# The first batch's attention in a new order of operations, and other slots for the weight splits between two MLP layers

## What was changed

In the prologue:

- Four of the five key pieces go to TensorE right after they are pooled, as matmuls with columns of the identity that put each head's keys into place (`keys_spread0`); the fifth, short piece is pooled and placed by TensorE itself from the raw rows (`keys_pool0`). GpSimd's mask step is gone for this batch. The copy out (`keys_out0`) goes in halves, and the scores and the maxima of a tile begin with the first half.
- The first query tile is loaded from ScalarE's queue at the start. Each of four value pieces is loaded by one transfer in place of two.
- The row sums of tiles 0 and 1 are folded three times on GpSimd (`row_sum0`), so that VectorE adds 9 elements in place of 72. The scaling of tile 2 moves from GpSimd to VectorE, and the scaling of the remainder columns is two operations in place of three.
- The low part of weight block 0 moves to GpSimd. ScalarE casts block 0 ahead of the third exponential, and blocks 2 and 3 behind the output of the attention.
- The filler is 22 transposes in place of 36 at the start, 4 in place of 20 at the softmax, and 20 at one place in place of 3 times 8 between the probability transposes.

At the border of the layers, the last unit takes the splits of 13 weight blocks in place of 11, and the first tile of the second layer those of 3 in place of 5; VectorE does these between `powers` and `rational` of a slot.

The diff, cut to its core:

```diff
-KV_INC = [16] * NC + [32] * KT + [48] * NR
+KV_INC = [16] * NC + [16] * KT + [48] * NR
-WREST = WDELAY + 2
+WREST = WDELAY
-BUSY_START = 36
-BUSY_SOFTMAX = 20
-BUSY_BETWEEN = 8
+BUSY_START = 22
+BUSY_SOFTMAX = 4
+BUSY_BETWEEN = 20
+    folds = [prob_t[:, i * (ROWS // 2):(i + 1) * (ROWS // 2)] for i in range(2)]
...
+    def scaled0(eng, i):
+        main, rem = main_rem(probs[i][0:AT, 0:ROWS])
+        inv = row_inv[0:AT, i, :].rearrange("p (h o) -> p h o", o=1)
+        eng.tensor_tensor(prob_s[i][0:AT, 0:H * SMAIN]..., main, inv.to_broadcast([AT, H, SMAIN]), ALU.mult)
+        for g in range(NR):
+            last = eng.tensor_tensor(turned..., four.to_broadcast([AT, 3, hh, SREM]),
+                                     inv4.to_broadcast([AT, 3, hh, SREM]), ALU.mult)
+        return last
...
 # SyncE
-                    for e in range(2):
-                        src = v_heads[one, 2 * (j - NC) + e, 0:SMAIN, :].rearrange("b s n -> (b s) n")
-                        sp.dma_start(dst[e * SMAIN:(e + 1) * SMAIN, :], src).then_inc(landed, 16)
+                    src = v_heads[one, 2 * (j - NC):2 * (j - NC) + 2, 0:SMAIN, :].rearrange("b h s n -> (b h) s n")
+                    sp.dma_start(dst, src).then_inc(landed, 16)
-                    for r in range(NAT):
+                    for r in range(1, NAT):
...
 # TensorE
+            def keys_spread0(c):
+                pe.wait_ge(kv_summed, c + 1)
+                for h in range(H):
+                    lo, hi = max(h * SP, c * P), min((h + 1) * SP, (c + 1) * P)
+                    if lo < hi:
+                        bank, rows = (bank_b, bank_a)[h // (H // 2)], slice(h % 2 * D, h % 2 * D + D)
+                        last = mm(bank[rows, lo % HALF0:lo % HALF0 + hi - lo], k_sum[:, c, :],
+                                  ident[:, lo - c * P:hi - c * P], start=True, stop=True,
+                                  tile_position=(0, h % 2 * D))
+                        if hi in (HALF0, (NC - 1) * P):
+                            last.then_inc(k0_psum, 1)
+            def keys_pool0():
+                c = NC - 1
+                pe.wait_ge(kv0_in[c], KV_INC[c])
+                for e in range(POOL):
+                    mm(bank_a[D:P, col:col + LASTROWS], kv_raw0[0:LASTROWS, c, e * D:(e + 1) * D],
+                       ident[0:LASTROWS, 0:LASTROWS], start=(e == 0), stop=(e == POOL - 1), tile_position=(0, D))
...
-            pe.wait_ge(masks_step, 6)
-            pe.wait_ge(ident3_done, 1)
-            keep_busy(BUSY_START)
+            pe.wait_ge(masks_step, 3)
+            keep_busy(BUSY_START, hid[1])
             q_transpose0(0)
+            keys_spread0(0)
+            keys_spread0(1)
+            keys_spread0(2)
+            keys_pool0()
+            keys_spread0(3)
             q_transpose0(1)
-            keys_transpose(-1)
             q_transpose0(2)
             for i in range(NAT):
                 scores(-1, 1, i)
-            keep_busy(BUSY_SOFTMAX)
-            pool_values0(0, KT, ident[:], 0)
-            pool_values0(KT, NPT, ident3[0:TR, :], KT * D)
+            keep_busy(BUSY_SOFTMAX, v_psum)
+            pool_values0(0, KT, ident[:], v_psum)
             prob_transpose0(0)
-            keep_busy(BUSY_BETWEEN)
+            pe.wait_ge(ident3_done, 1)
+            pool_values0(KT, NPT, ident3[0:TR, :], v_rem_psum)
             prob_transpose0(1)
-            keep_busy(BUSY_BETWEEN)
             prob_transpose0(2)
-            keep_busy(BUSY_BETWEEN)
+            pe.wait_ge(pt_lo_done, 1)
+            keep_busy(BUSY_BETWEEN, bank_a)
             for m in range(KT):
                 prob_v(-1, 1, m)
...
 # ScalarE
-                        if WDELAY <= f < NF - 2:
+                        if WDELAY <= f:
                             split_w_hi(NF + f - WDELAY)
...
+            act.dma_start(q_raw0[0:AT, 0, :]..., q[0, :, 0:AT, :]...).then_inc(q0_in[0], 16)
             nc.scalar.preload_act_table_set("natural_log_exp_and_others")
-            keys_out(-1)
-            for i in range(NAT):
-                att_exponent(-1, 1, i)
+            act.wait_ge(k2_zeroed, 1)
+            q_out0(0)
+            keys_out0(0)
+            keys_out0(1)
+            q_out0(2)
+            att_exponent(-1, 1, 0)
+            att_exponent(-1, 1, 1)
             split_w_hi(0)
-            values_hi(-1)
+            att_exponent(-1, 1, 2)
+            values_main_hi(-1)
             prob_hi(-1, 1, 0)
+            values_rem_hi(-1)
             prob_hi(-1, 1, 1)
             prob_hi(-1, 1, 2)
             split_w_hi(1)
-            for c in range(2, PRE_W - 1):
-                split_w_hi(c)
             for m in range(KT):
                 x_hi(-1, 1, m)
-            for t in range(LAG):
-                exponent(t, t)
-                g_hi(t, t)
+            split_w_hi(2)
+            exponent(0, 0)
+            g_hi(0, 0)
+            split_w_hi(3)
+            exponent(1, 1)
+            g_hi(1, 1)
...
 # VectorE
+                if isinstance(t, int) and ELAG <= t <= ELAG + WREST:
+                    split_w_lo(2 * NF - WREST + t - ELAG - 1)
...
-                    if last and WDELAY < f < NF - 1:
+                    if last and WDELAY < f:
                         split_w_lo(NF + f - WDELAY - 1)
...
-            for j in range(NC):
+            for j in range(NC - 1):
                 pool_piece(-1, j)
-            for i in range(NAT):
-                q_out0(i)
+            q_out0(1)
             shift_scores(-1, 1, 0)
             shift_scores(-1, 1, 1)
             normalise(-1, 1, 0)
             shift_scores(-1, 1, 2)
             normalise(-1, 1, 1)
             normalise(-1, 1, 2)
-            split_w_lo(0)
-            values_lo(-1)
+            scale_probs0(2)
             prob_lo(-1, 1, 0)
+            values_main_lo(-1)
             prob_lo(-1, 1, 1)
+            values_rem_lo(-1)
             prob_lo(-1, 1, 2)
-            split_w_lo(1)
             for m in range(KT):
                 x_lo(-1, 1, m)
+            split_w_lo(1)
...
 # GpSimd
-            keys_expand(-1)
+            row_sum0(0)
+            row_sum0(1)
+            scale_probs(-1, 1, 0)
+            scale_probs(-1, 1, 1)
+            split_w_lo0()
             pool.wait_ge(r_mask_step, 2)
-            for i in range(NAT):
-                scale_probs(-1, 1, i)
```

More of the change, by code:

```diff
@@ L73 @@
 UP_EARLY = [10, 12]
-BUSY_START = 36
-BUSY_SOFTMAX = 20
-BUSY_BETWEEN = 8
+BUSY_START = 22
+BUSY_SOFTMAX = 4
+BUSY_BETWEEN = 20
 PRE_W = 5
+HALF0 = ROWS // 2
 def build(nc, q, k, v, w1_in, w1_out, w2_in, w2_out, coef_a, coef_b, out):
@@ L194, in build @@
     q0_bank = (hid[1], acc[0], acc[2])
-    v_psum = hid[0]
+    v_psum, v_rem_psum = hid[0], hid[1]
     def v_pooled(b):
         if pro(b):
-            t = v_psum[:, 0:NPT * D].rearrange("p (c d) -> p c d", c=NPT)
-            return t[:, 0:KT, :], t[:, KT:NPT, :]
+            return (v_psum[:, 0:KT * D].rearrange("p (c d) -> p c d", c=KT),
+                    v_rem_psum[:, 0:NR * D].rearrange("p (c d) -> p c d", c=NR))
         return v_sum[:, 0:KT, :], v_sum[:, KT:NPT, :]
@@ L227, in build @@
     k2_done = sem("k2_done")
+    k2_zeroed = sem("k2_zeroed")
+    k0_psum = sem("k0_psum")
+    k2_half = sem("k2_half")
+    q0_done = [sem(f"q0_done{i}") for i in range(NAT)]
+    scores_half = sem("scores_half")
+    sum0_done = sem("sum0_done")
+    prob0_done = [sem(f"prob0_done{i}") for i in range(NAT)]
+    v0_hi_done = sem("v0_hi_done")
+    v0_lo_done = sem("v0_lo_done")
+    w_lo0_done = sem("w_lo0_done")
     v_hi_done = sem("v_hi_done")
@@ L305, in hid_b @@
         return hid[(f + (3 if isinstance(t, int) and t > LAST else 2)) % 4]
+    def scaled0(eng, i):
+        main, rem = main_rem(probs[i][0:AT, 0:ROWS])
+        inv = row_inv[0:AT, i, :].rearrange("p (h o) -> p h o", o=1)
+        eng.tensor_tensor(prob_s[i][0:AT, 0:H * SMAIN].rearrange("p (h s) -> p h s", h=H),
+                          main, inv.to_broadcast([AT, H, SMAIN]), ALU.mult)
+        hh = H // NR
+        for g in range(NR):
+            turned = prob_s[i][0:AT, H * SMAIN + g * AT:H * SMAIN + (g + 1) * AT]
+            four = rem[:, hh * g:hh * (g + 1), :].rearrange("p (o h) s -> p o h s", o=1)
+            inv4 = row_inv[0:AT, i, hh * g:hh * (g + 1)].rearrange("p (c h o) -> p c h o", c=1, o=1)
+            last = eng.tensor_tensor(turned.rearrange("p (c h s) -> p c h s", c=3, s=SREM),
+                                     four.to_broadcast([AT, 3, hh, SREM]),
+                                     inv4.to_broadcast([AT, 3, hh, SREM]), ALU.mult)
+        return last
     block = nc.Block()
@@ L411, in unit @@
                         if c == 0:
-                            sp.wait_ge(qt_done, b * 6 + (3 * half + 6))
+                            sp.wait_ge(qt_done, b * 6 + (3 * half + 3))
                             sp.sem_inc(sp_waited, 1)
@@ L483, in keys_transpose @@
             def keys_transpose(b):
-                pe.wait_ge(k_exp_done, b + 2)
```

(167 more changed lines are left out.)

2 lines of the change are left out of this document (added).

## What the kernel has to compute

```python
def _attn_ref(q, k, v):                      # (8, 8, 576, 64) each
    k_p = k.reshape(B, H, S // 8, 8, D).mean(axis=3)     # 72 pooled rows per head
    v_p = v.reshape(B, H, S // 8, 8, D).mean(axis=3)
    scores = (1 / sqrt(D)) * q @ k_p.T
    attn = exp(scores - max(scores))
    attn = attn / (sum(attn) + 1e-09)
    return attn @ v_p

x = attn_out as (4608 tokens, 512)
h = x @ w1_in;  g = where(h > 0, h, exp(min(h, 0)) - 1);  x2 = g @ w1_out     # 512 -> 2048 -> 512
h = x2 @ w2_in; P = a0 + a1*h + a2*h^2 + a3*h^3
Q = 1 + |b0|*|h| + |b1|*h^2;  out = (P / (Q + 1e-6)) @ w2_out                 # 512 -> 2048 -> 512
```

## Baseline

| what | before |
|---|---|
| time, median of three | 1742.2 us (1740.98 to 1742.79) |
| the profiled execution's own time | 1740.86 us |
| its span in the profile | 1739.1 us |
| TensorE busy | 1727.2 us, 99% |
| VectorE, ScalarE, GpSimd busy | 1139.9, 1040.2, 534.4 us |
| granted TensorE clock, mean | 1.00 |

### One profiled run, no edit

The page is one execution under the profiler, slowest core; times in us unless marked ns, Lnnn a source line. Parts: engine busy times, 40 slices in busy tenths (PEclk is TensorE's granted clock), DMA queues, the critical chain, the costliest instruction groups (busy, mean ns, idle before and its releaser), DMA issues. The chain is left out here.

```text
span 1739.1 us, 30328 instructions
## 1 busy us (share of the span) xinstructions
PE 1727.2 (99%) x10434; PEld 1569.5 (90%) x10434; DVE 1139.9 (66%) x1958; ACT 1040.2 (60%) x2009; POOL 534.4 (31%) x532
## 2 busy tenths in 40 slices
PE   8999999999999999999999999999999999999999
PEld 8999999999999999999998778888888888888887
DVE  7865556645565556555536877777777777777776
ACT  4654444454444545445467777777777676767675
POOL 3433333322333333233342323232323232222222
PEclk9999999999999999999999999999999999999999
DMA  8532323223323243232243010101010000101000
GB/s 226 145 86 62 89 65 92 70 70 87 78 67 85 61 93 75 70 85 48 56 147 123 1 49 1 49 1 50 0 36 14 24 24 1 48 0 48 0 25 25
DMA packets 269437, 103.29 MB, mean 59 GB/s; under 512 B 221328, under 2 KB 245904, under 8 KB 269328
## 3 DMA queue, kind: packets, MB, share of 16 engines
q1 hardware_dynamic: 269040, 101.30, 22.6%
q10 hardware_dynamic: 288, 0.52, 0.1%
HBM read 69.64 MB, written 32.15 MB: 59 GB/s over the span
## 5 line engine op out<-in xcount | busy, mean ns | idle before, releaser
L1321 POOL TENSOR_TENSOR ga_lo<-g_a,ga_hi 128x288 fp32r<-128x288 f32 x256 | 218.9, 855 | 599.0 <-ACT ga_hi L809 598.8
L1331 POOL TENSOR_TENSOR gb_lo<-g_b,gb_hi 128x512 fp32r<-128x512 f32 (+1 forms) x145 | 189.2, 1305 | 527.2 <-ACT gb_hi L856 527.2
L1109 DVE SCALAR_TENSOR_TENSOR g_a<-e_a,hid 128x288 f32<-128x288 f32 x256 | 115.8, 452 | 282.6 <-ACT e_a L803 280.2
L568 PE MATMUL hid<-xa_hi,w_hi 128*128 128x288 f32 x960 | 287.4, 299 | 0.0
L568 PE MATMUL hid<-xa_hi,w_lo 128*128 128x288 f32 x960 | 283.1, 295 | 0.0
L568 PE MATMUL hid<-xa_lo,w_hi 128*128 128x288 f32 x960 | 282.7, 294 | 0.0
L596 PE MATMUL acc<-ga_hi,w_hi 128*128 128x288 f32 x1024 | 279.4, 295 | 0.0
L597 PE MATMUL acc<-ga_hi,w_lo 128*128 128x288 f32 x1024 | 279.2, 294 | 0.0
L633 PE MATMUL acc<-w_hi,gb_hi 128*128 128x512 f32 x572 | 227.2, 397 | 2.8 <-ACT gb_hi L856 1.3
L618 PE MATMUL hid<-xb_lo,w_hi 128*128 128x512 f32 x572 | 225.5, 394 | 0.0
L618 PE MATMUL hid<-xb_hi,w_lo 128*128 128x512 f32 x572 | 225.4, 394 | 0.0
(11 more groups left out here) (149 smaller groups left out, 3349.3 us busy)
## 6 DMA issues: line engine op xcount, KB each, us to landing
p_t<-prob_t SPq DMA_DIRECT2D x135, 96.0 KB, 2.2
pt_lo<-p_t SPq DMA_DIRECT2D x45, 288.0 KB, 2.9
x_t<-x_sb SPq DMA_DIRECT2D x64, 144.0 KB, 1.8
xb_lo<-x_t SPq DMA_DIRECT2D x9, 1024.0 KB, 5.1
out<-out_sb SPq DMA_DIRECT2D x34, 256.0 KB, 2.3
q_raw<-in_q SPq DMA_DIRECT2D x240, 36.0 KB, 1.9
kv_raw<-in_k SPq DMA_DIRECT2D x32, 256.0 KB, 3.4
kv_raw<-in_v SPq DMA_DIRECT2D x64, 128.0 KB, 3.9
```

The source lines that it names most:

```text
L568: last = mm(hid[f % 2][:, 0:UN], w[:, f, c * P:(c + 1) * P], x[half][:, c, :], start=(n == 0), stop=(n == 3 * KT - 1))
L1109: nc.vector.scalar_tensor_tensor(out=g_a[:, f % 2, :], in0=e_a[:, f % 2, :], scalar=-1.0, in1=hid[f % 2][:, 0:UN], op0=ALU.add, op1=ALU.ma ...
L1321: nc.gpsimd.tensor_tensor(ga_lo[:, f % 2, :], g_a[:, f % 2, :], ga_hi[:, f % 2, :].bitcast(F32), ALU.subtract).then_inc(ga_lo_done, 1)
L1331: nc.gpsimd.tensor_tensor(gb_lo[f // 2 % 2][:, f % 2, cs], g_b[:, f % 2, cs], gb_hi[f // 2 % 2][:, f % 2, cs].bitcast(F32), ALU.subtract). ...
```

## A guess before measuring

TensorE, busy 99% of the span, was taken as the bound, leaving only an earlier first multiplication by weights to win. Keys 2.3, softmax 1.9 and output 0.8 us sum to 5.0: 1742.2 to 1737.2 us, range 1734.2 to 1740.3.

## Timing with the edit

The edit cost 0.97% of the run time.

The changed kernel takes 1759.76 us (median of four), the kernel before 1742.43: a ratio of 1.0097, with a 95% interval of 1.0085 to 1.0110. It is 17 us slower where 5 us less were forecast.

The account below looks back on a forecast made before the run.

Parts of the forecast that it names:

- The chain to the first multiplication by weights sets what can move: Prologue: a chain over all engines decides until the first multiplication by weights at 30.25 us; its start can be won.
- the one on a load, weight block 0 landing as late as 19.03 us: Prologue: block 0 lands only about when its cast ran before; some 3 us lost, 1740.2 us; no chance of its own.
- Keys 2.3 us earlier, first maximum at 10.6 us: Prologue keys: mask step and one VectorE pooling go; first maximum at about 10.6 us instead of 12.89, 2.3 us less.
- Softmax 1.9 us shorter: Prologue, 12.89 to 27.44 us: tile 2 leaves GpSimd, VectorE's row sums shrink; 14.5 us becomes 12.6, 1.9 us less.
- Output to weights 0.8 us shorter: Prologue, 27.44 to 30.25 us: three casts no longer precede the attention's output, about 0.8 us less.
- Nothing at the border: Border of the layers: TensorE waits 1.3 us once, after the moved splits are over; nothing was counted.
- The third exponential waits for block 0: Prologue softmax: it waits for weight block 0 and its 1.03 us cast, taking back part of the softmax gain.
- The rival, TensorE at its lower clock for lack of filler, 1743.5 us: Prologue: thinned filler slows 40 matmuls, costing 5.3 us, 1742.5; about 1743.5 with slower transposes; slower overall given 0.07.
- an earlier start is worth its whole length: After the prologue: TensorE's matmuls fix the time, so all 5.0 us of earlier start were counted in the total.

## Afterwards

### Why the prediction was wrong

The main cause of the measured loss is the loading of a value piece by one transfer in place of two. With that alone undone, the changed kernel took 1738.3 us in place of 1759.76; put alone into the kernel before, it made 1763.79 out of 1742.4. The merged transfer reads two blocks of 64 rows with a gap between them (72 rows per head, of which 64 are taken), so its source is a pattern of 2 by 64 rows, while each of the two old ones was one run of 64 rows. While only merged transfers ran, the DMA share was 0.13 and the rate 51 GB/s; before, the stretch with the value loads, among others, showed 0.85 to 1.24 and 212 to 232 GB/s.

The Trainium skill, page "DMA: Bandwidth & Descriptors", section "Why a DMA increments its semaphore by 16 and not by 1", says that a DMA is spread over the largest number of engines, at most 16, that divides the size of the slowest dimension of both its patterns. By that rule the merged transfer runs on 2 engines, a share of 0.125, and the trace agrees with 0.13. The same page, section "Rules for kernel authors", has the advice that follows: put a dimension whose size is a multiple of 16 outermost. The two old transfers did, with 64 rows. No run keeps one transfer and changes the order of its dimensions: that the transfer is the cause is measured, that its outer size of 2 is the trait that does it rests on this rule and on the share.

How 4 slow transfers become 17 us: they share SyncE's queue with the weights. It took 11.62 us to issue them, and the weights' first load went out at 21.94 us. Values were complete at 30.7 us and weight block 0 at 33.4. As the loads of all later batches are merged too, VectorE waits up to 5.7 us for a piece, and TensorE behind it; with two transfers for the first batch alone 7.6 of the 21.5 us stayed, of which the trace shows 5.1 before the second layer.

Step by step:

- *The chain to the first multiplication by weights sets what can move.* Right: it moved from 30.25 to 44.83 us. But the chain was followed through engines alone, keys, softmax, output. The transfer of the values, which the change lists, wasn't on it. That is the step that failed: the transfer was put at nothing without a reason, and it measured 21.5 us. No rival was put on it either; the one on a load, weight block 0 landing as late as 19.03 us, was priced at 3 us, and the block came at 33.4.
- *Keys 2.3 us earlier, first maximum at 10.6 us.* The mechanism was right: with two transfers it started at 11.07 us, 1.8 us earlier.
- *Softmax 1.9 us shorter.* Wrong even without the transfer: from the first maximum to the first output product it took 17.5 us (11.07 to 28.58) in place of 14.55, so 3.0 longer. GpSimd's split of weight block 0, moved there by the change, came behind its scalings with no gap, and held a VectorE operation on 96x8 elements for 3.26 us; with the split on VectorE again it took 0.38. And TensorE's clock fell to 0.50 near 21 us, so that 20 fillers took 3.92 us in place of 2.35 and the product waited behind them. With the split on VectorE and 8 more fillers the clock stayed at 1.00 in the execution traced.
- *Output to weights 0.8 us shorter.* Nearly right: with two transfers 2.2 us in place of 2.8, so 0.6.
- *Nothing at the border.* Wrong: with two transfers everywhere the new slots were worth 3.4 us by the medians (1741.7 with the old ones, 1738.3 with the new). The traces show 1.6 of it as two long steps less and a later first product; another 1.8 is a shorter mean step of the second layer, which other kernels with the new slots don't have, so it is not shown to be theirs. The wait of 1.3 us came after the moved splits, as the prediction said, and still went with them. A likely reading, not tested, is that the splits had put VectorE and ScalarE behind and that TensorE's lead ran out steps later.
- *The third exponential waits for block 0.* It did not with two transfers: the cast ran from 16.27 to 17.32 us, and the exponential's own input came at 17.75. In the changed kernel it did: the input was there at 18.5 us, and the exponential ran at 34.35, behind the cast of the late block.
- *The rival, TensorE at its lower clock for lack of filler, 1743.5 us.* The clock did fall, but not at that price: in the changed kernel it followed from the wait for values, and with two transfers it cost some 1.6 us of start, as the run with more filler shows (29.25 to 27.68 us).

What is left of the new order without the transfer is nothing that can be measured: with two transfers and the old border the ratio was 0.9995 (0.9985 to 1.0005). Whether an earlier start is worth its whole length, as the prediction took for granted, stays open in part. With the split on VectorE the weights began 1.5 us earlier, and the traced execution ended 1.5 us earlier, but the median moved by only 0.2. With more filler as well they began 3.1 us earlier than without both. Of these 2.0 were left at the second layer, since the first unit also waits for the splits of the weight blocks, and the block loaded behind the queries was issued no earlier (28.41 us against 28.18); longer steps of the second layer, 5.581 us on average in place of 5.568 over 140 steps, took the rest, and what makes them longer is not known.

### What to carry to other kernels

Before merging two transfers into one, look at the slowest dimension of both sides: a merged source with a gap can have an outer dimension of 2 where each part alone had 64. Price a changed load by its rate and by what is queued behind it, not by the number of issues saved. When work moves to an idle engine, look for the engine that it can hold up there: run on GpSimd, the weight split held VectorE up, and run on VectorE it held GpSimd up.

### What the runs showed of the hardware

A transfer with an outer dimension of 2 moved 51 to 54 GB/s at a DMA share of 0.13 to 0.14, in both kernels that had it, and made the queue that issued it slow: 11.19 and 11.62 us for four issues, where eight transfers of 64 rows took 6.59 us before.

A VectorE operation on 96x8 elements, 0.17 us elsewhere, started while GpSimd went through scalings and a 128x1024 subtraction without a gap, and ended only 0.03 us after the subtraction, 3.26 us later. The Trainium skill, page "SBUF — State Buffer", section "Who interferes with whom", says that VectorE and GpSimd share a pair of ports, held for a whole instruction, and that a `tensor_scalar` may need it. The trace agrees that the operation was held. But work on GpSimd does not always keep it out: in the kernel before, an operation of this kind took 0.49 us and got through between two of GpSimd's scalings. The reverse showed too: with the subtraction on VectorE, GpSimd's two `vb_rem` pieces beside it took 2.82 us in place of 1.18.

TensorE's granted clock fell to 0.50, its 1.2 GHz level, from 21 to 27 us in the kernel with two transfers and the weight split back on VectorE, where the engine had idled about half of the microsecond from 17 to 18 us and was busy right before and after it. With eight small transposes in that gap, 1.04 us of work, it stayed at 1.00, its 2.4 GHz level. These are two executions, one of each kernel; the mean clocks of the others, 0.998 to 1.000 without the eight and 0.999 to 1.000 with them, show that neither kernel behaves alike each time.
